# Attention and two dense layers on one core: score offset, order of transposes, and VectorE's order of copies

**Profiler page.** One profiled execution on the slowest core, in us unless ns is written; L12 is line 12 of the kernel. 1 busy time (PEld: TensorE's weight loads), 2 busy tenths in 40 slices (PEclk: granted clock), 3 DMA queues, 4 the chain that ended last, 5 costly groups with the idle time before them and its releaser, 6 DMA issues.

```text
span 1316.4 us, 25695 instructions
## 1 busy us (share of the span) xinstructions
PE 1257.0 (95%) x9808; PEld 1102.9 (84%) x9808; DVE 829.2 (63%) x1599; ACT 639.3 (49%) x1201; POOL 517.6 (39%) x582
## 2 busy tenths in 40 slices
PE   5899999999999988999999999998999999999998
PEld 4677777777777758999999999988999999999997
DVE  2777777777777858877767676897343434343432
ACT  3666776777677645544444343555232323232322
POOL 5666677777776626611111111475111111111110
PEclk9899999999999999999999999999999999999999
DMA  3223222332222103200000000231000000000000
GB/s 90 71 76 105 56 56 55 88 89 58 74 55 56 51 1 104 73 1 1 0 0 0 0 0 0 73 113 57 1 24 2 18 6 12 12 8 16 0 24 25
DMA packets 85915, 51.07 MB, mean 39 GB/s; under 512 B 40512, under 2 KB 75328, under 8 KB 85824
## 3 DMA queue, kind: packets, MB, share of 16 engines
q1 hardware_dynamic: 85824, 49.82, 14.1%
HBM read 45.09 MB, written 4.72 MB: 38 GB/s over the span
## 4 chain that ended last, share of the span: by engine, by line
PE 49%; DVE 8%; POOL 3%; ACT 1%; issue 1%; DMA 0%; POOLq 0%; ACTq 0%; DVEq 0%
PE y_ps L850 25%; PE h_ps L827 24%; DVE act_out L1014 3%; DVE act_out L1021 1%; POOL arg L804 1%; DVE act_out L1007 1%; DVE act_out L1029 1%; DVE arg L996 1%; POOL w_out_late_lo L789 1%; POOL w_in_late_lo L789 1%; ACT act_out L917 0%; DVE x_lo L989 0%; ACT x_hi L971 0%; ACT g_hi L934 0%; DMA stage<-in_moe_w_out_dram 0%
## 5 line engine op out<-in xcount | busy, mean ns | idle before, releaser
L594 DVE TENSOR_SCALAR_CACHE_REDUCE probs<-score_ps 128x1152 f32<-128x1152 f32 x144 | 190.4, 1356 | 86.8 <-PE score_ps L400 86.8
L342 POOL TENSOR_SCALAR probs<-probs,exp_inv 128x1152 f32<-128x1152 f32 x144 | 175.6, 1231 | 127.7 <-DVE exp_inv L586 127.7
L934 ACT ACTIVATE g_hi<-act_out 128x384 fp32r<-128x384 f32 x192 | 100.9, 525 | 244.7 <-DVE act_out L1029 203.4
L1001 DVE TENSOR_SCALAR arg<-h_ps 128x384 f32<-128x384 f32 x96 | 53.5, 558 | 233.6 <-PE h_ps L827 233.6
L549 ACT ACTIVATE probs<-probs,neg_max 128x1152 f32<-128x1152 f32 x144 | 180.9, 1258 | 28.3 <-DVE probs L594 28.3
L827 PE MATMUL h_ps<-x_hi,w_in_late_lo 128*128 128x384 f32 x576 | 193.4, 336 | 0.0
L827 PE MATMUL h_ps<-x_hi,w_in_late_hi 128*128 128x384 f32 x576 | 193.4, 336 | 0.0
L827 PE MATMUL h_ps<-x_lo,w_in_late_hi 128*128 128x384 f32 x576 | 193.1, 335 | 0.0
L804 POOL TENSOR_SCALAR act_out<-act_out 128x384 f32<-128x384 f32 x96 | 51.2, 533 | 341.8 <-ACT act_out L926 341.8
L439 PEld LDWEIGHTS ring_ps<-ident,probs 64*128 64x128 f32 x2592 | 126.1, 139 | 54.0 <-issue 30.5
L804 POOL TENSOR_SCALAR arg<-arg 128x384 f32<-128x384 f32 x96 | 63.2, 659 | 261.2 <-DVE arg L996 261.2
(11 more groups left out here) (90 smaller groups left out, 2880.6 us busy)
## 6 DMA issues: line engine op xcount, KB each, us to landing
k_raw<-in_k_dram SPq DMA_DIRECT2D x32, 288.0 KB, 4.2
v_raw<-in_v_dram SPq DMA_DIRECT2D x32, 288.0 KB, 3.1
q_raw<-in_q_dram SPq DMA_DIRECT2D x32, 256.0 KB, 3.7
stage<-in_moe_w_in_dram SPq DMA_DIRECT2D x32, 256.0 KB, 2.7
stage<-in_moe_w_out_dram SPq DMA_DIRECT2D x32, 256.0 KB, 2.6
out_dram<-stage SPq DMA_DIRECT2D x12, 192.0 KB, 2.2
out_dram<-stage SPq DMA_DIRECT2D x12, 128.0 KB, 2.3
q_raw<-in_q_dram SPq DMA_DIRECT2D x32, 32.0 KB, 3.6
```

The lines of the kernel that those rows point to most:

```text
L342: nc.gpsimd.tensor_scalar(probs[:, r, hd, :], probs[:, r, hd, :], exp_inv[:, r, hd:hd + 1], 1.0, ALU.mult, ALU.mult).then_inc(probs_made, 1)
L594: nc.vector.tensor_scalar(probs[:, r, hd, :], score_ps[:, hd * S:(hd + 1) * S], -SCORE_SCALE, None, ALU.mult, ALU.min, accum_out=neg_max[: ...
L934: nc.scalar.activation(g_hi[:, j % HR, :], act_out[:, j % HR, :], ACT.Copy)\
```

**Timings so far.**

- profiled execution: 1318.26 us, span 1316.4 us
- TensorE busy (matmul / weight load): 95% / 84%
- VectorE, ScalarE, GpSimd busy: 63%, 49%, 39%
- attention, 190 to 320 us of the span: TensorE matmul, VectorE, ScalarE, GpSimd busy: 124.44, 97.38, 92.68, 95.52 of 130 us
- granted TensorE clock in that stretch: 1.00
- last score matmul issued about: 471 us

**Computes.**

```python
def _attn_ref(q, k, v):                    # 4 x 8 heads, 1152 positions, head size 64
    q_pool = q.reshape(B, H, S // 2, 2, D).mean(axis=3)
    scores = scale * np.matmul(q_pool, k.transpose(0, 1, 3, 2))
    scores = scores - np.max(scores, axis=-1, keepdims=True)
    attn = np.exp(scores)
    attn = attn / (np.sum(attn, axis=-1, keepdims=True) + 1e-09)
    return np.matmul(attn, v).astype(np.float32)
...
x = attn_out.transpose(0, 2, 1, 3).reshape(2304, 512)
h = x @ w_in;  x = (h * np.cos(h)) @ w_out                 # 512 -> 2048 -> 512
h = x @ w_in2; out = np.where(h > 0, h, exp(min(h, 0)) - 1) @ w_out2
```

**Patch.** Scores begin at column 128 of the score banks, so that the pieces of head 0 are 384, 512 and 256 columns wide instead of 512, 512 and 128, and those of head 1 are 256, 512 and 384 instead of 384, 512 and 256. They are issued in four parts instead of three, and the two halves of the input transposes come one part later. In the slot `MIX` the second head's big transposes come ahead of the inputs, and their second bank is copied by VectorE after the drain instead of by ScalarE. VectorE's guard and reciprocal stand between the slot's first two bank copies instead of behind both. The waits of the weighted sums follow the new assignment.

```diff
+            FROM = 5 * BANK // 2 - S
...
-                return one + prep + two + summed
+                return one + two + prep if i == MIX else one + prep + two + summed
...
             def by_act(e):
-                return e[0] in ("rest", "k", "q") or e[0] == "big" and e[2] == 1
+                if e[0] == "big":
+                    return e[2] == 1 and ((e[1] + LAG) % SLOTS != MIX or e[3] == 0)
+                return e[0] in ("rest", "k", "q")
...
-                        at = S if hd == 1 else 0
+                        at = FROM + (S if hd == 1 else 0)
...
-                    one, two, three = 2 * BANK, 3 * BANK - S, 4 * BANK - S
+                    one, two = BANK - FROM, 2 * BANK - FROM
+                    three, four = S - two, S - one
                     if i == MIX:
                         if part == 0:
-                            for begin in range(0, S, BANK):
+                            for begin, end in ((0, one), (one, two), (two, S)):
                                 for w in range(3):
-                                    last = score(None, begin, min(begin + BANK, S), w)
+                                    last = score(None, begin, end, w)
                             last.then_inc(scores_made, 1)
                     elif part == 0:
-                        score(0, one, S, 0)
-                        score(1, two, three, 0)
-                        score(0, one, S, 1)
-                        score(0, one, S, 2).then_inc(shared_bank_left, 1)
-                        score(0, 0, BANK, 0)
-                        score(1, two, three, 1)
+                        score(0, two, S, 0)
+                        score(1, three, four, 0)
+                        score(0, two, S, 1)
+                        score(0, two, S, 2).then_inc(shared_bank_left, 1)
+                        score(1, three, four, 1)
+                        score(0, one, two, 0)
                     elif part == 1:
-                        score(0, 0, BANK, 1)
-                        score(1, two, three, 2)
-                        score(0, 0, BANK, 2)
-                        score(1, three, S, 0)
-                        score(1, three, S, 1)
+                        score(1, three, four, 2)
+                        score(0, one, two, 1)
+                        score(1, four, S, 0)
+                        score(0, one, two, 2)
+                        score(1, four, S, 1)
+                    elif part == 2:
+                        score(0, 0, one, 0)
+                        score(1, four, S, 2)
+                        pe.wait_ge(shared_bank_left, p * FULL + i + 1)
+                        score(1, 0, three, 0)
                     else:
-                        score(0, BANK, one, 0)
-                        score(1, three, S, 2)
-                        pe.wait_ge(shared_bank_left, p * FULL + i + 1)
-                        score(1, 0, two, 0)
-                        score(0, BANK, one, 1)
-                        score(1, 0, two, 1)
-                        score(0, BANK, one, 2)
-                        score(1, 0, two, 2).then_inc(scores_made, 1)
+                        score(0, 0, one, 1)
+                        score(1, 0, three, 1)
+                        score(0, 0, one, 2)
+                        score(1, 0, three, 2).then_inc(scores_made, 1)
...
                     if turned:
                         turn_rest(n, 1)
+                    if exists(p):
+                        scores(p, i, 1)
+                    if i == MIX and turned:
+                        turn_big(n, 1)
                     for e in prep:
                         turn_input(e, 0)
                     if exists(p):
-                        scores(p, i, 1)
+                        scores(p, i, 2)
                     for e in prep:
                         turn_input(e, 1)
                     if exists(p):
-                        scores(p, i, 2)
-                    if turned and heads_of(n) == 2:
+                        scores(p, i, 3)
+                    if i != MIX and turned and heads_of(n) == 2:
                         turn_big(n, 1)
...
                 def slot(p, i):                                  # VectorE
                     n = p * SLOTS + i
-                    for e in entries(p, i):
-                        if e[0] == "big" and not by_act(e):
-                            turned_copy(e)
+                    first = [e for e in entries(p, i) if e[0] == "big" and e[2] == 0]
+                    for e in first[:1]:
+                        turned_copy(e)
                     if 0 < n <= TILES:
                         guarded_sum(n - 1)
                         inverse(n - 1)
+                    for e in first[1:]:
+                        turned_copy(e)
                     if exists(p):
                         for hd in range(heads_of(n)):
                             drain(n, hd)
                     for e in entries(p, i):
                         if e[0] == "o":
                             summed(e)
+                        elif e[0] == "big" and e[2] == 1 and not by_act(e):
+                            turned_copy(e)
```

More of the change, by code:

```diff
@@ L488, in weighted @@
                         n = p * SLOTS + (2 if half == 0 else MIX)
-                        wait_taken(pe, last_turned(n))
-                        wait_taken(pe, ("big", n, 0, 1))
+                        if half == 0:
+                            wait_taken(pe, ("big", n, 1, 0))
+                            wait_taken(pe, ("big", n, 1, 1))
+                        else:
+                            wait_taken(pe, ("big", n, 0, 1))
+                            wait_taken(pe, ("rest", n))
                     wait_bank_free(pe, e)
@@ L593, in drain @@
                     r = n % SETS
-                    nc.vector.tensor_scalar(probs[:, r, hd, :], score_ps[:, hd * S:(hd + 1) * S], -SCORE_SCALE, None,
+                    nc.vector.tensor_scalar(probs[:, r, hd, :], score_ps[:, FROM + hd * S:FROM + (hd + 1) * S], -SCORE_SCALE, None,
                                             ALU.mult, ALU.min, accum_out=neg_max[:, r, hd:hd + 1])\
```

**Effect.** The kernel now needs 1.2% less time.

The changed kernel takes 1302.85 us (median of 4 runs, 1301.79 to 1303.44) against 1318.34 us: ratio 0.9879, 95% interval 0.9864 to 0.9894. All of it lies in the attention stage: the last score matmuls are issued at about 456 us of the span instead of 471, and the span is 14.8 us shorter (1301.6 us).

A forecast was written before the change was run, and what follows sets the result against it. The prediction took TensorE to set the pace in the attention stage. It summed 1318.5 - 19 + 3 - 2 = 1300 us, then took 1303 us because VectorE has less room, range 1291 to 1317 us.

The forecast's parts named there:

- The stop at the first bank copy vanishes, worth 60 x 0.32 = 19 us: Two-head slots: 0.32 us stop before input transposes, in four slots of each of 15 pairs, should vanish: 19 us gained.
- the 117 stops: Attention-stage stops before transposes put down to issue, 42.6 us; the 19 us was said to fit a good half.
- The pieces of 128 columns that become 256, and MIX: 2 us: Slot without a weighted sum: score pieces of 128 columns become 256, perhaps 0.1 us per slot, counted as 2 us gained.
- The guard between the copies gives back 3 us: Second copy comes some 0.5 us later, stopping the second big transpose 0.1 us in half of the slots: 3 us lost.
- The new order in MIX gains next to nothing: Slot without a weighted sum: PE waits 0.74 us before the next slot; nearly nothing gained there apart from wider pieces.
- The new path: Slot without a weighted sum: VectorE's drain (302.57, 1.36 us), then one copy of 0.65 us, free at about 304.7.
- the lesser room that VectorE has: Attention slots: a shorter slot leaves VectorE less room, so 1303 us was taken instead of the summed 1300.

**Why the prediction was right in its total and wrong in its terms.**

The main cause: TensorE sets the pace, and in three of the four two-head slots of a pair it stopped (0.32, 0.34 and 0.21 us) for a ring bank that VectorE was still copying. Putting five score matmuls ahead of the input transposes takes the stop away, and only with that do score pieces of at least 256 columns save something in the two-head slots: 0.08 or 0.09 us in each, where alone they saved 0.02 us or less. These two edits without the rest took 1300.86 us against 1317.27 us (ratio 0.9875), as much as the whole change (1302.85 us, ratio 0.9879). The change with the input transposes alone put back took 1312.67 us.

Point by point:

- *The stop at the first bank copy vanishes, worth 60 x 0.32 = 19 us.* The mechanism was right, the size was not. One slot's stop was taken for four. The kernel before has it in three slots of a pair, 0.32, 0.34 and 0.21 us, and the idle time before these transposes is 12.1 us in all, not 19; so they are some 40 of the 117 stops and not a good half. The late input transposes alone shortened a pair from 28.51 to 27.82 us, which is 0.69 x 15 = 10 us, and the kernel from 1318.67 to 1311.13 us; the trace of that run lost 6 us again in four places where the granted clock fell to 0.50. Why a slot gained less than its stop was long (0.25, 0.19 and 0.13 us), and slot 3, where no stop is listed, 0.12 us, stays open.
- *The pieces of 128 columns that become 256, and MIX: 2 us.* Mis-sized the other way. Alone they took the kernel to 1313.89 us and a pair to 28.36 us; on top of the late input transposes they took a pair from 27.82 to 27.38 us, 0.09 us in each of its five intervals, 0.44 x 15 = 6.6 us. In two-head slots the narrow pieces stand ahead of the stop, and while it stood the way from the big transposes to the input transposes was 1.55 us with either pieces, with a stop of 0.34 or 0.33 us. The two parts are not a sum.
- *Why a narrow piece is dear.* The slot MIX shows it on the full array, first the kernel before, then the one after (start us, us):

```profile
301.86 0.39 PE L400 MATMUL score_ps<-k_hi,q_lo 128*128 128x512 f32 x1
...
302.09 0.22 PE L400 MATMUL score_ps<-k_hi,q_hi 128*128 128x128 f32 x1
302.09 0.19 PEld L400 LDWEIGHTS score_ps<-k_lo,q_hi 128*128 128x128 f32 x1
302.15 0.27 PE L400 MATMUL score_ps<-k_lo,q_hi 128*128 128x128 f32 x1
302.20 0.19 PEld L400 LDWEIGHTS score_ps<-k_hi,q_lo 128*128 128x128 f32 x1
...
302.26 0.28 PE L400 MATMUL score_ps<-k_hi,q_lo 128*128 128x128 f32 x1
```

```profile
292.21 0.27 PE L406 MATMUL score_ps<-k_hi,q_hi 128*128 128x256 f32 x1
292.21 0.19 PEld L406 LDWEIGHTS score_ps<-k_lo,q_hi 128*128 128x128 f32 x1
292.32 0.28 PE L406 MATMUL score_ps<-k_lo,q_hi 128*128 128x256 f32 x1
292.32 0.19 PEld L406 LDWEIGHTS score_ps<-k_hi,q_lo 128*128 128x128 f32 x1
292.44 0.28 PE L406 MATMUL score_ps<-k_hi,q_lo 128*128 128x256 f32 x1
```

  Each matmul needs a weight load of its own, and these start 0.11 us apart with pieces of 128 columns (302.09, 302.20) and of 256 (292.21, 292.32): half the columns for the same step. That the weight load sets this step is inferred from the rows; no run tried it by itself. The whole score block of MIX, from its first matmul to the start of its drain, went from 1.98 us (300.59 to 302.57) to 1.87 us (290.88 to 292.75). The Trainium skill, page "TensorE: Matmul & The Clock Gate", section "LDWEIGHTS (loading the stationary operand)", says that a weight load costs by its columns, about columns / 1.2 in ns. An estimate by it for 128 weight columns is 107 ns, and the step of 0.11 us agrees (one load is listed with 0.19 us, but the loads overlap).
- *The guard between the copies gives back 3 us.* The cost was there, in another place. It was forecast as 0.1 us in half of the slots; it came as 0.33 us in one of a pair's five intervals, from the first drain of slot 2 to that of slot 3 (5.86 us against 5.53 with the guard put back behind both copies), because the guard, held beside GpSimd's subtraction, took 0.68 us and now stood ahead of the second copy. It was held before the change too (0.39 us) and is with the guard put back (0.69 us), where no copy is behind it. That is 5 us over 15 pairs. The earlier guard gave 0.15 us back at the end of the slot MIX (4.99 against 5.14 us), 2 us, and only together with the new order in MIX: with either undone it is 5.14 us. With the guard put back a pair took 27.38 us instead of 27.54, so by the traces the move costs 2.4 us in all; the times, 1302.34 and 1302.85 us, do not resolve it.
- *The new order in MIX gains next to nothing.* Held: with it undone the kernel took 1303.60 us, within the spread of the runs. The new path is the one that was forecast: the next slot starts 2.12 us after the drain's start, 2.25 us before.

The terms summed to 1300 us, and 3 us were added for the lesser room that VectorE has. No run shows that lesser room: with the guard put back, stops of the weight loads on VectorE's copies are 1.1 us in all, as before the change. So the total of 1303 us met 1302.85 us by luck: a stop counted 9 us too high, pieces counted about 5 us too low and the 3 us added came near to balancing, and the pieces' share came from a dependence between the two parts that the prediction did not see.

**What to carry to other kernels.**

Look at a stop in each slot of the period rather than multiplying one, and count it by the instruction that it stands before, not by what it is put down to: a stop of the same length can move from one row of waits to another. An idle time of the weight loads is not yet time lost: here 12.1 us of it were worth 10 us, and unevenly (0.25 us where the stop was 0.32, 0.19 where it was 0.34, 0.13 where it was 0.21, and 0.12 where none was listed). Two parts that give little alone may be worth measuring together when one stands ahead of a stop that the other removes. A tiny instruction put between two copies that TensorE waits for can cost far more than its own length, if it can be held by the engine beside it.

**What the runs showed of the hardware that was not expected.**

VectorE's addition on 128x2 numbers took 0.68 us instead of 0.17 while GpSimd's subtraction on 128x384 ran, and ended 0.02 us after it; it comes once in each of 14 pairs. It is so in the kernel before as well, at 0.39 us, and with the late input transposes alone at 0.58 us: the addition begins at another time there and ends 0.02 us behind the subtraction all the same. An addition on 128x1 numbers is not held: with the guard put back it took 0.14 us at 294.94, inside another subtraction of GpSimd (294.57, 1.28 us). With the late input transposes alone the granted clock fell to 0.50 for about 3 us at four of 15 like places in the trace, each time 1.5 us longer. The kernel before has the same wait of TensorE there (0.74 us) and, from the second pair on, no such fall. The whole change has a wait of 0.62 us at the same place, and there the interval is 4.99 to 5.01 us, 4.68 us in the last pair, with none longer. Which condition decides between them was not tried.
